# Softplus tiles in groups of two, a PSUM bank of their own for running sums, a new slot table and fewer output transfers

**Profiler page.** How to read it: one execution, slowest core, us unless ns; L and a number is a source line. 1 busy time by engine, 2 the same in 40 slices (tenths; PEclk the granted TensorE clock), 3 DMA queues, 4 the chain that set the end, 5 groups by cost and what they waited for, 6 DMA issues and landing times.

```text
span 777.5 us, 10960 instructions
## 1 busy us (share of the span) xinstructions
PE 731.6 (94%) x4340; PEld 645.0 (83%) x4340; DVE 371.6 (48%) x694; ACT 341.2 (44%) x634; POOL 72.4 (9%) x36
## 2 busy tenths in 40 slices
PE   1389999999999999999999999999999999999995
PEld 0178898999999999999888888888888888888884
DVE  5968878698778775457533122221212212122122
ACT  7686657877867774557433111321113211111110
POOL 0000000000000000000024000440106401011010
PEclk9999999999999999999999999999999999999998
DMA  9720101002111000005051023000220000000111
GB/s 298 256 62 1 42 21 42 21 22 62 31 33 42 2 21 1 2 1 163 2 159 47 0 75 100 16 14 1 74 89 27 14 1 14 0 14 1 54 41 44
DMA packets 41487, 37.14 MB, mean 48 GB/s; under 512 B 2808, under 2 KB 39896, under 8 KB 41432
## 3 DMA queue, kind: packets, MB, share of 16 engines
q1 hardware_dynamic: 41432, 36.39, 15.0%
HBM read 33.98 MB, written 2.38 MB: 47 GB/s over the span
## 4 chain that ended last, share of the span: by engine, by line
PE 87%; DVE 6%; ACT 3%; issue 2%; DMA 1%; SPq 0%; DVEq 0%; ACTq 0%
PE h_bank L1199 12%; PE h_bank L1201 12%; PE h_bank L1200 12%; PE o_s L1245 6%; PE o_s L1254 6%; PE o_s L1248 6%; PE x_bank L1254 4%; PE x_bank L1248 4%; PE x_bank L1245 4%; PE h_bank L1196 3%; PE x_bank L1084 2%; PE x_bank L1090 2%; PE o_s L1224 2%; PE x_bank L1142 2%; PE x_bank L1134 1%
## 5 line engine op out<-in xcount | busy, mean ns | idle before, releaser
L1029 DVE SCALAR_TENSOR_TENSOR gel<-h_bank,geh 128x512 fp32r<-128x512 f32 x96 | 66.4, 692 | 295.1 <-ACT geh L800 295.1
L800 ACT ACTIVATE geh<-h_bank 128x512 fp32r<-128x512 f32 x96 | 57.3, 597 | 302.2 <-PE x_bank L1254 157.6
L1199 PE MATMUL h_bank<-xh,wl 128*128 128x512 f32 (+1 forms) x528 | 186.8, 354 | 0.0
L1201 PE MATMUL h_bank<-xh,wh 128*128 128x512 f32 (+1 forms) x528 | 180.1, 341 | 0.0
L1200 PE MATMUL h_bank<-xl,wh 128*128 128x512 f32 (+1 forms) x528 | 180.1, 341 | 0.0
L1199 PEld LDWEIGHTS h_bank<-xh,wl 128*128 128x128 f32 x528 | 100.3, 190 | 12.4 <-issue 0.3
L1200 PEld LDWEIGHTS h_bank<-xl,wh 128*128 128x128 f32 x528 | 100.1, 190 | 12.4 <-issue 0.3
L1201 PEld LDWEIGHTS h_bank<-xh,wh 128*128 128x128 f32 x528 | 99.9, 189 | 11.3
L647 POOL TENSOR_TENSOR wl<-w_raw,wh 128x768 fp32r<-128x768 f32 x24 | 44.2, 1842 | 525.0 <-ACT wh L775 524.8
L791 ACT ACTIVATE sp<-sp 128x256 f32<-128x256 f32 x96 | 39.9, 415 | 77.7 <-DVE sp L967 77.5
L967 DVE TENSOR_SCALAR sp<-h_bank 128x256 uint32<-128x256 uint32 x96 | 40.5, 422 | 47.2 <-PE h_bank L1201 45.6
(11 more groups left out here) (187 smaller groups left out, 1167.1 us busy)
## 6 DMA issues: line engine op xcount, KB each, us to landing
w_raw<-weights SPq DMA_DIRECT2D x96, 192.0 KB, 3.3
share<-shares SPq DMA_DIRECT2D x12, 256.0 KB, 3.3
b_v<-v_rows SPq DMA_DIRECT2D x5, 384.0 KB, 3.2
b_ai<-im_rows SPq DMA_DIRECT2D x4, 384.0 KB, 3.2
b_ar<-re_rows SPq DMA_DIRECT2D x4, 384.0 KB, 3.2
b_k<-k_rows SPq DMA_DIRECT2D x4, 384.0 KB, 3.1
b_q<-q_rows SPq DMA_DIRECT2D x4, 384.0 KB, 3.4
out_t<-acc SPq DMA_DIRECT2D x8, 192.0 KB, 2.4
```

What stands on the lines that cost most here:

```text
L800: act.activation(geh[:, g % NG, :], h_bank[g % NH][:], ACT.Relu).then_inc(g_hi, 1)
L1029: dve.scalar_tensor_tensor(gel[:, g % NG, :], h_bank[g % NH][:], 0.0, geh[:, g % NG, :].bitcast(F32), ALU.max, ALU.subtract).then_inc(ge_l ...
L1199: pe.matmul(dst, w_l[:, k, :], xh[:, k, cols], start=k == 0, stop=False)
L1201: mm = pe.matmul(dst, w_h[:, k, :], xh[:, k, cols], start=False, stop=k == KC - 1)
```

**Old kernel.**

| | before |
|---|---|
| time, three runs | 777.57, 777.74, 779.93 us (median 777.74) |
| profiled execution | 779.24 us, its span 777.5 us |
| TensorE, matmul / weight load | 731.6 us (94%) / 645.0 us (83%) |
| VectorE / ScalarE / GpSimd | 371.6 / 341.2 / 72.4 us |
| chain that ended last | TensorE 87%, VectorE 6%, ScalarE 3%, issue 2%, DMA 1% |
| mean granted TensorE clock | 0.993 |

**Reference program.**

```python
mag = sqrt(a_re**2 + a_im**2); scale = minimum(mag, 0.999) / (mag + 1e-6)
for t in range(S):                                   # 768 steps
    S_re, S_im = ar*S_re - ai*S_im + outer(k_t, v_t), ar*S_im + ai*S_re
    y[:, :, t] = einsum('bhd,bhde->bhe', q_t, S_re)
x = y.transpose(0, 2, 1, 3).reshape(B * S, H * D)    # 1536 x 384
h = x @ w_in                                         # 1536 x 2048
x = (maximum(h, 0) + log1p(exp(-abs(h)))) @ w_out    # softplus, 1536 x 384
p = domain_probs / (domain_probs.sum(-1, keepdims=True) + 1e-9)
for e in range(4):
    out += p[:, e:e+1] * (maximum(x @ w1[e], 0) @ w2[e])
```

**Modification.**

- In the softplus part, two tiles (128 x 256 each) now share one PSUM bank, and VectorE and ScalarE take them as one group of 128 x 512 in each of their steps. VectorE's first step waits for the second tile of the group. `sp` grows from three to four tiles.
- The third bank of `h_bank` is now kept for the running sums (`sum_l`, `sum_p`) of pairs 1 to 5; the sums of earlier chunks and all steps of a chunk have new bank assignments and new waits (`use`, `ring_before`, `sum_of`).
- The slot tables are laid out anew.
- Three constants for ScalarE's bias come from VectorE memsets in place of the transfer of `consts`. The cos and sin factors are applied to both halves of q and k in one instruction in place of two.
- The last output block is stored with one transfer for both batches in place of one for each (6 transfers in place of 12), and its last third is scaled, added and stored in two halves.

```diff
@@ -37,6 +37,7 @@
 
 LEADS = (56, 72, 52, 36, 36, 36)
 NH = 3
+NSP = 4
...
-        sq=(0, 2), m2=(1, 3), lnm2=(0, 4), rmag=(2, 5), lneps=(3, 7), mag0=(5, 8), magerr=(6, 12), halfmin=(1, 8),
-        logr=(5, 12), mag=(6, 13), absre=(8, 11), den=(11, 15), lnden=(13, 16), rden0=(15, 17), denerr=(16, 16),
-        rden=(18, 20), tan=(20, 20), neg=(12, 18), sum_l=(1, 13), e_l=(14, 17), end_l=(19, 22), trig=19, log=31,
-        atan=(21, 22), signed=(21, 25), theta=(21, 25), k_e=(17, 26), q_e=(24, 25), sum_p=(21, 22), frac=(25, 25),
-        sin=(23, 25), q=(25, 27), k=(26, 27), turn=(31, 34), score=(31, 35), second=(34, 36), intra=((35,) * 8, (37,)
-        * 8), ys=(35, 39), x=(36, 41), kv=(41, 41)),
+        sq=(0, 0), m2=(0, 0), lnm2=(0, 1), rmag=(1, 1), lneps=(5, 5), mag0=(0, 2), magerr=(0, 10), halfmin=(5, 12),
+        logr=(5, 13), mag=(2, 11), absre=(6, 9), den=(5, 12), lnden=(8, 15), rden0=(14, 16), denerr=(15, 20),
+        rden=(16, 20), tan=(17, 23), neg=(15, 22), sum_l=(4, 10), e_l=(15, 17), end_l=(16, 25), trig=20, log=28,
+        atan=(22, 22), signed=(22, 23), theta=(22, 23), k_e=(23, 23), q_e=(17, 19), sum_p=(17, 28), frac=(23, 27),
+        sin=(26, 28), q=(28, 30), k=(28, 30), turn=(33, 37), score=(35, 39), second=(36, 40), intra=((38,) * 8, (42,)
+        * 8), ys=(42, 46), x=(49, 49), kv=(51, 55)),
     1: dict(
-        sq=3, m2=5, lnm2=5, rmag=6, mag0=10, magerr=15, lneps=8, mag=15, halfmin=8, absre=15, logr=21, den=15,
-        row_l=27, lnden=17, rden0=17, denerr=19, rden=21, sum_l=(36, 40), tan=25, neg=23, e_l=(39, 40), end_l=(43,
-        45), trig=-1, atan=25, log=-1, signed=29, theta=35, row_p=38, k_e=50, q_e=39, sum_p=(42, 48), frac=(46, 46),
-        sin=51, q=(50, 54), k=(50, 56), turn=(56, 62), score=(58, 63), second=(59, 65), inter=((59,) * 8, (66,) * 5 +
-        (68,) * 3), intra=((59,) * 3 + (60,) * 5, (68,) * 8), ys=(60, 68), kv=(62, 69), x=(62, 69)),
+        sq=4, m2=2, lnm2=7, rmag=7, mag0=10, magerr=10, lneps=8, mag=11, halfmin=27, absre=9, logr=28, den=15,
+        row_l=28, lnden=18, rden0=18, denerr=20, rden=20, sum_l=(33, 39), tan=26, neg=31, e_l=(37, 40), end_l=(37,
+        42), trig=-1, atan=26, log=-1, signed=31, theta=31, row_p=38, k_e=43, q_e=49, sum_p=(43, 50), frac=(49, 50),
+        sin=53, q=(54, 59), k=(54, 60), turn=(56, 63), score=(57, 64), second=(58, 65), inter=((58,) * 7 + (59,) * 1,
+        (65,) * 4 + (66,) * 1 + (68,) * 1 + (69,) * 2), intra=((59,) * 1 + (60,) * 2 + (62,) * 5, (69,) * 8), ys=(62,
+        69), kv=(62, 69), x=(62, 70)),
...
-HI_SLOT = (-46, -35, -34, -29, -25, -18, -10, -8, -6, 14, 15, 15, 21, 23, 24, 28)
-LO_SLOT = (3, 6, 6, 7, 9, 9, 9, 12, 14, 16, 17, 20, 25, 25, 28, 29)
+HI_SLOT = (-48, -42, -41, -34, -32, -26, -14, -13, -6, 3, 14, 21, 23, 24, 24, 28)
+LO_SLOT = (4, 4, 5, 9, 9, 9, 11, 11, 11, 17, 19, 23, 25, 27, 27, 29)
...
         keep = cst[:, 2 * P:2 * P + CHUNKS + 1]
-        half_pi, ln_bias, one = [cst[:, 2 * P + CHUNKS + i:2 * P + CHUNKS + i + 1] for i in (1, 2, 3)]
+        bias = sb("bias", [P, 3])
+        half_pi, ln_bias, one = [bias[:, i:i + 1] for i in range(3)]
 
         main = ExitStack()
         spare = ExitStack()
...
-            return ys_of[c] if p == 0 else ys
+        def use(n, i):
+
+
+
+            return h_bank[i % 2] if n == 2 else x_bank[i % 3]
+
+        def ring_before(n):
+
+            return {1: 0, 2: 0, 3: 1}.get(n, n - 1)
+
+        def sum_of(n, phase):
+
+
+            if n > 2:
+                return h_bank[2][:, 0:DM]
+            return o_s[:, phase * TB:phase * TB + DM] if n == 2 else x_bank[phase][:, 0:DM]
+
+        def tile_bank(g):
+
+            if g < S_TILES:
+                return h_bank[g // 2 % 2][:, g % 2 * PT:(g % 2 + 1) * PT]
+            return h_bank[g % NH][:]
+
+        def group(t, i, n):
+
+            return t[:, 2 * i % n:2 * i % n + 2, :].rearrange("p i t -> p (i t)")
+
+        def y_rows(n):
+            return ys_of[n - 1] if n <= B else ys
...
@@ -629,13 +664,12 @@
                                 c = 2 * (tb - 1) + i
                                 sy.dma_start(out[:, :, (b * CB + c) * P:(b * CB + c + 1) * P],
                                              acc[:, :, tok(c, b)]).then_inc(stored, 16)
-            for j in range(KC):
-                sy.wait_ge(last_added, j + 1)
-                for i in range(2):
-                    for b in range(B):
-                        c = 2 * (NTB - 1) + i
-                        sy.dma_start(out[:, j, (b * CB + c) * P:(b * CB + c + 1) * P],
-                                     acc[:, j, tok(c, b)]).then_inc(stored, 16)
+            for n, (j, part) in enumerate(LAST_PARTS):
+                sy.wait_ge(last_added, n + 1)
+                for c in range(part.start // PT, part.stop // PT):
+                    sy.dma_start(out[:, j, :].rearrange("p (b c t) -> p b c t", b=B, c=CB)[:, :, c, :],
+                                 acc[:, j, c * PT:(c + 1) * PT].rearrange("p (b t) -> p b t", b=B)
+                                 ).then_inc(stored, 16)
             sy.wait_ge(stored, STORED)
...
@@ -709,18 +743,17 @@
                     wait(act, "lnden", n)
                     act.activation(w2[:, cs, :], w2[:, cs, :], ACT.Exp, scale=-1.0).then_inc(done["rden0"], 1)
                 for c in range(B):
+                    n = 2 * p + c + 1
                     if at(p, s, "e_l", c):
-                        b_l = bank_of(p - 1, 7 + c)
-                        wait(act, "sum_l", 2 * p + c + 1)
-                        wait(act, "den", c + 1 if p == 0 else p + 2)
-                        act.activation(w_g[:, c, :], b_l[:, 0:DM], ACT.Exp, scale=-1.0).then_inc(done["exp_nl"], 1)
-                        act.activation(w3[:, c, :], b_l[:, 0:DM], ACT.Exp).then_inc(done["exp_l"], 1)
+                        wait(act, "sum_l", n)
+                        wait(act, "den", n if p == 0 else p + 2)
+                        act.activation(w_g[:, c, :], sum_of(n, 0), ACT.Exp, scale=-1.0).then_inc(done["exp_nl"], 1)
+                        act.activation(w3[:, c, :], sum_of(n, 0), ACT.Exp).then_inc(done["exp_l"], 1)
+                    if at(p, s, "end_l", c):
+                        wait(act, "sum_l", n)
+                        act.copy(row_l[FIRST:FIRST + 1, c, :], sum_of(n, 0)[LAST:LAST + 1]).then_inc(done["end_l"], 1)
                 for c in range(B):
-                    if at(p, s, "end_l", c):
-                        b_l = bank_of(p - 1, 7 + c)
-                        act.copy(row_l[FIRST:FIRST + 1, c, :], b_l[LAST:LAST + 1, 0:DM]).then_inc(done["end_l"], 1)
...
-                act.wait_ge(h_read, g + 1)
-                act.wait_ge(o_done, g - NG + 1)
-                act.copy(gh[:, g % NG, :], sp[:, g % NH, :]).then_inc(g_hi, 1)
+            def log1p_exp(i):
+                act.wait_ge(e_in, i + 1)
+                act.activation(group(sp, i, NSP), group(sp, i, NSP), ACT.Exp).then_inc(e_exp, 1)
+                act.wait_ge(e_exp, i + 1)
+                act.activation(group(sp, i, NSP), group(sp, i, NSP), ACT.Ln, bias=one).then_inc(e_log, 1)
+
+            def hi_of(i):
+                act.wait_ge(h_read, i + 1)
+                act.wait_ge(o_done, 2 * i + 2 - NG)
+                act.copy(group(gh, i, NG), group(sp, i, NSP)).then_inc(g_hi, 1)
 
             natlog()
...
-                if 0 <= g < S_TILES:
-                    act.wait_ge(e_in, g + 1)
-                    act.activation(sp[:, g % NH, :], sp[:, g % NH, :], ACT.Exp).then_inc(e_exp, 1)
-                    act.wait_ge(e_exp, g + 1)
-                    act.activation(sp[:, g % NH, :], sp[:, g % NH, :], ACT.Ln, bias=one).then_inc(e_log, 1)
-                if SF < g <= S_TILES:
-                    hi_of(g - 1)
+                if 0 <= g < S_TILES and g % 2:
+                    log1p_exp(g // 2)
...
-                        dve.tensor_tensor(qp[:, c, :, 0, :], heads(w_q, c), heads(w2, c), ALU.mult).then_inc(done["q_re"], 1)
-                        dve.tensor_tensor(qp[:, c, :, 1, :], heads(w_q, c), heads(w3, c), ALU.mult).then_inc(done["q_im"], 1)
+                        dve.tensor_tensor(qp[:, c], twice(w_q, c), cos_sin(p, c), ALU.mult).then_inc(done["q_cs"], 1)
...
-            def lo_of(g):
-                dve.wait_ge(g_hi, g - SF + 1)
-                dve.tensor_tensor(gl[:, g % NG, :], sp[:, g % NH, :], gh[:, g % NG, :].bitcast(F32),
-                                  ALU.subtract).then_inc(g_lo, 1)
-
-            def minus_abs(g):
-                dve.wait_ge(h_ready, g + 1)
-                if g - NH >= SF:
-                    dve.wait_ge(g_lo, g - NH - SF + 1)
-                dve.tensor_scalar(sp[:, g % NH, :].bitcast(U32), h_bank[g % NH][:, 0:PT].bitcast(U32), 0x80000000, None,
+            def lo_of(i):
+                dve.wait_ge(g_hi, i - SF // 2 + 1)
+                dve.tensor_tensor(group(gl, i, NG), group(sp, i, NSP), group(gh, i, NG).bitcast(F32), ALU.subtract
+                                  ).then_inc(g_lo, 1)
+
```

(179 more changed lines are left out.)

143 lines of the change are left out of this document (76 added, 67 removed).

**Estimate beforehand.** The prediction took TensorE to bound the kernel, leaving only its idle time to win. Gains of 1.5 us each in middle, start and end sum to 4.5 us, taking 777.7 to 773.2 us, range 768.5 to 777.8.

**After the run.** The edit saved 1.2% of the run time.

The changed kernel took 768.92 us (median of 4 runs, 768.11 to 770.17) beside 778.14 us before (median of 4 runs); the ratio is 0.9875, with a 95% interval of 0.9862 to 0.9888. It is faster, by 9.2 us, twice the 4.5 us that were forecast.

A forecast was written before the change was run, and what follows sets the result against it.

The forecast's parts named there:

- The bound: Whole kernel: TensorE bounds it with unchanged work, busy 335.7 of 340 us from 60 to 400 us; only idle time can be won.
- The start: First 60 us: about 2.2 us of ScalarE's 2.84 us wait for constants goes, not all reaching the first tile; 1.5 us counted.
- the sums no longer wait for a shared bank: Start, with the new slots: sums stop waiting for a shared bank; counted within the start's 1.5 us.
- The middle: 60 to 400 us: groups of two save VectorE some 20 us, easing the attention queue; 1.5 of 4.3 us idle time back.
- The end: Behind the last matmul: two issues per column group free the queue; last issue ends at about 771.7 us, 1.5 us gained.
- The way to the slower side: Groups: TensorE waits for second tile and later low part, 0.15 us at 40 groups, 6 us, giving 779.5 us; slower 0.13.

**Why the forecast of 4.5 us was half of what came.**

**The main cause.** The change gained 9.2 us (ratio 0.9875, 0.9862 to 0.9888), and all of it but the end is time in which TensorE stood idle or ran its matmuls at the lower clock. One part is shown by a run: one instruction over 128x512 in place of two over 128x256 on ScalarE and VectorE. With groups, banks and slots kept but every pass split in two, the kernel took 773.07 us in place of 768.92 us, so 4.2 us of the gain hang on it. The other part, of about the same size (9.2 less 4.2 leaves 5.0 us, with the end in it), is what the new slots and the new banks do together to TensorE's idle time in the start and to the clock. By the traces 4.0 us of idle time went from the first 60 us, and the matmuls took 2.8 us less. Splitting the passes brought neither the idle time of the start (28.7 us, 29.2 us in the changed kernel) nor a lower clock back. Putting the old slots of pairs 0 to 2 back on the new banks brought both: the kernel took 784.44 us, with 7.0 us more idle time of TensorE, 5.1 of it before 100 us, and its clock was at the lower level for 20 us. The end gave 0.8 us by the traces. These shares come from different views and runs and need not add up.

**The bound was right.** TensorE bounds the kernel and its work did not change (4340 matmuls in both); everything won is idle time of TensorE in the start or the middle, its clock, or the end. The forecast priced three of these four.

**The step that failed most: the clock had no term.** The same matmuls cost 731.6 us before and 728.8 us after. Before, the granted clock was 0.84 from 60 to 70 us, right behind the 3.92 us that TensorE stood waiting for pair 1, and 0.83 from 130 to 140 us. Windows of the kernel before (the number behind GpSimd's count is the granted clock) show the two stretches at 0.50, and one that keeps 1.00:

```profile
60.00:63.00 3.00, 3.00 (x14) 2.80 (x15) 2.78 (x6) 1.93 (x3) 0.00 (x0) 0.50 0.00 0
134.80:138.20 3.40, 3.40 (x11) 2.29 (x10) 1.29 (x2) 1.75 (x4) 0.00 (x0) 0.50 0.00 0
185.00:195.00 10.00, 8.99 (x71) 8.33 (x70) 9.05 (x17) 7.28 (x15) 0.00 (x0) 1.00 0.11 37
```

In the second stretch the timeline shows what it costs:

```profile
134.47 2.65 PE L1064 MATMUL x_bank<-t,cst 128*128 128x384 f32 x4 [0.83 <-DVE t L850]
...
137.34 0.41 PE L1201 MATMUL h_bank<-xh,wh 128*128 128x256 f32 x1
137.55 0.41 PE L1199 MATMUL h_bank<-xh,wl 128*128 128x256 f32 x1
...
138.32 0.28 PE L1200 MATMUL h_bank<-xl,wh 128*128 128x256 f32 x1
138.45 0.28 PE L1201 MATMUL h_bank<-xh,wh 128*128 128x256 f32 x1
```

Behind a wait of 0.83 us the starts of the 256-column products lie 0.21 us apart, then 0.12 to 0.13 us: the lower level (1.2 GHz) and the full one (2.4 GHz). Ten microseconds at a mean of 0.84 and ten at 0.83 are 1.6 and 1.7 us of lost clock, 3.3 us in all, of which the busy time shows 2.8 us. In the changed kernel the clock is 1.00 in both stretches. The Trainium skill, page "TensorE: Matmul & The Clock Gate", Part 1, says that the gate passes half of the pulses when the array has not been busy and all of them when it has; the spacings of 0.21 and 0.12 us agree with half and all. Which waits lower the clock the runs do not settle. In the kernel before, the clock fell around a wait of 0.83 us but stayed at 1.00 around one of 1.0 us between 185 and 195 us. In the kernel with the passes split it was 1.00 from 60 to 400 us with waits of up to 0.9 us. So the length of a wait does not decide it by itself. The two falls are those of one profiled execution; over seven executions of the kernel before the mean clock of the span was 0.993 to 0.995, and over four of the changed kernel 0.997 or 0.998.

**The start: 1.5 us forecast, 4.0 us measured, and by another way.** The forecast argued that ScalarE's first Ln need no longer wait 2.84 us for the constants, and that this reaches the first hidden tile in part. The constants' wait is gone, but the first Ln starts at 6.48 us in place of 6.98 us only: the new table queues the squares of both chunks ahead of it, and ScalarE waits for the input of the second chunk instead (0.88 and 0.40 us).

```profile
5.12 0.52 ACT L716 ACTIVATE t<-b_ar 128x384 f32<-128x384 f32 x1 [0.88 <-DMA b_ar<-re_rows]
6.05 0.52 ACT L719 ACTIVATE t<-b_ai 128x384 f32<-128x384 f32 x1 [0.40 <-DMA b_ai<-im_rows]
6.48 0.60 ACT L724 ACTIVATE t<-t,bias 128x384 f32<-128x384 f32 x1
```

The first hidden tile begins at 54.6 us before and at 54.4 us after: next to nothing arrived there. What went was the wait behind it, 3.92 us for the turned q of pair 1, now 0.61 us. It stood among TensorE's waits before, as 6.5 us in all for that line with the longest 3.9 us, and was not priced. In the trace the first sum of pair 1's logarithms runs at 37.1 us in place of 46.8 us (first before, then after), since it is queued ahead of pair 0's scores and has a bank; its phases, sin, cos and q follow earlier.

```profile
46.79 0.81 PE L1064 MATMUL x_bank<-spare_h,cst 128*128 128x384 f32 x2
```

```profile
37.09 1.34 PE L1099 MATMUL h_bank<-spare_h,cst 128*128 128x384 f32 x2
```

The forecast also had the sums no longer wait for a shared bank. The new bank is kept from the other steps of the attention, but the two sums of a pair now share it. That the memsets gain nothing is argued from the start of the tile; it was not tried with a run.

**The old slots do not fit the new banks.** With the old slots for pairs 0, 1 and 2 put back into the changed kernel it took 784.44 us, more than the 778.39 us of the kernel before on the same chip; with those of pairs 0 and 1 alone 787.90 us. One bank for both sums of a pair makes the second wait for the reader of the first (waits of 1.9 and 1.3 us in the first of these), and where other work of TensorE is queued behind, it waits too: the first hidden tile began at 60.9 us and 65.5 us. More than half of the loss is the clock behind these waits. In the profiled executions TensorE was busy for 8.3 and 11.5 us more than in the changed kernel, for the same matmuls, and idle for 7.0 and 7.8 us more. No run has the new slots on the old banks or the new banks alone in the old kernel, so what either would do by itself is open.

**The middle: 1.5 us forecast, 3.0 us of idle time measured.** The forecast took the groups as relief for VectorE, 0.15 us a pass, and said nothing of ScalarE. It had taken the difference of two durations, but in a queue the next instruction starts before the last has ended: 256-column passes started 0.33 us apart (125.95 and 126.28 us) and 512-column ones take 0.60 us (128.66 and 129.26 us), which is 0.06 us for a group's pass, not 0.15 us. On VectorE the whole kernel saved 10.4 us, half of the 20 us. On ScalarE it saved 21.2 us, and that is the engine whose copies TensorE waited for when the passes were split: 3.7 of 4.1 us. With the passes split 2.8 of the 3.0 us of idle time were back. The kernel before waited there mainly for VectorE, 2.9 us in three waits for the step that adds the carried row (line 850). In the old table of pairs 3 to 5 it stands in the slot of the sum that reads it, in the new table one slot earlier, and the waits are gone; whether that one number would have removed them was not tried.

**The end: 1.5 us forecast, 0.8 us measured.** The forecast had the queue free after two issues for each column group, so that the last issue ends 1.5 us sooner. This came: the last issue ends 2.6 us behind the last matmul in place of 4.1 us (761.83 less 759.28, and 773.21 less 769.07), and it starts 0.04 us behind its add (760.99 and 761.03 us). The step that failed is the one behind it, which the forecast took as unchanged: from the last issue to the end of the span it is 5.1 us in place of 4.3 us. The last transfer now carries 128 KB in place of 64 KB, its issue took 797 ns in place of 432 ns, and it landed 2.9 us after the start of its issue in place of 1.6 us. First before, then after:

```profile
L637 SPq DMA_DIRECT2D out_t<-acc x1: 432/432/432, 772.8 to 772.8; - x1
DMA to landing us min/median/max: 1.6/1.6/1.6
```

```profile
L670 SPq DMA_DIRECT2D out_t<-acc x1: 797/797/797, 761.0 to 761.0; - x1
DMA to landing us min/median/max: 2.9/2.9/2.9
```

With the old end put back the kernel took 769.33 us, and the stretch behind the last matmul was 8.1 us in its trace.

**The way to the slower side did not come.** The forecast feared that a group's second tile and the later low part make TensorE wait at many groups. In the changed kernel TensorE has 1.3 us of idle time from 60 to 400 us, and none of its waits there is for a high or low part. The 6 us of this way were 0.15 us at each of 40 groups, a guess that no row of a wait stood behind; added to the 773.2 us they give 779.2 us, and not the 779.5 us that were forecast for it.

**What to carry to other kernels.**

Where TensorE is full but for a few waits, list every wait of it over half a microsecond with its reader and its clock behind it, and price both; a wait of 3.9 us here also cost 1.6 us of slow matmuls, and one of 1.9 us in another version of the kernel was followed by 20 us at the lower clock. Count what a merged pass saves on each engine from the starts of neighbours in the queue, and look at the engine whose small copies TensorE needs, even if another is busier. Where two steps of TensorE use one bank, the reader of the first stands on TensorE's path: queue it soon behind, and do not keep an old queue order when the banks change.

**What the runs showed of the hardware.**

- A 0.83 us wait of TensorE was followed by 3 us of matmuls at half the start rate (0.21 us in place of 0.12 us for 256 columns). A wait of 1.0 us in the same kernel and waits of 0.4 to 0.9 us in the kernel with split passes were not.
- Behind a wait of 1.9 us the granted clock stayed at 0.50 for 20.5 us in which TensorE was busy for 17.4 us (old slots on the new banks).
- Exp over 128x256 took 409 ns and over 128x512 632 ns on ScalarE, so one of half the columns took 65% of the time; two of them queued back to back cost less than their durations (34.7 us for 96, in place of 30.3 us for 48 of 128x512). On VectorE neighbouring passes of 256 columns start 0.33 us apart and of 512 columns 0.60 us apart.
- A last output transfer with twice the bytes (128 KB in place of 64 KB, rows of both batches in one) landed 2.9 us after the start of its issue in place of 1.6 us; one transfer of each was read.
